# First head's bits placed by ScalarE and VectorE, scores over 76 rows, and an output tail with four banks

### What is the reference?

```python
# 1. attention in 16 heads (B=2, H=8, S=768, D=64), keys only of the same 6-bit hash bucket
q_bits = (q @ proj > 0); k_bits = (k @ proj > 0)
mask   = q_bucket[:, None] == k_bucket[None, :]
scores = where(mask, q @ k.T / 8, -1e9)
attn   = softmax(scores) @ v
# 2. token mixing x + (U V) x and an MLP (512 -> 2048 -> 512)
# 3. four causal experts (head size 64), two of them taken per token by a gate
for e in range(4):
    q, k, v = x @ wq[e], x @ wk[e], x @ wv[e]
    ye = softmax(causal(q @ k.T / 8)) @ v @ wo[e]
    out += gate[..., e] * ye
```

### What was edited?

The zero fills of rows 64 to 127 of `q_hb` and `k_lb` go, and the second score product reads 76 rows. The bits of head 0 are written by two ScalarE and two VectorE copies in place of four DMAs, and three filler products stand ahead of the first hash product in place of four. In the experts' tail the last head's first fold moves ahead of the second half's value products; the output tiles of batch 1 follow in a loop of their own, with four accumulator banks and four buffers; tiles 0 to 3 are turned once the first half of the heads' mix is there; the last tile is multiplied, copied and stored in two halves of 256 columns.

```diff
-            for rows in mask_rows[1:]:
-                last = nc.vector.memset(rows, 0.0)
-            last.then_inc(cast, 1)
             dve.wait_ge(made, 4)
...
-            nc.gpsimd.memset(mask_rows[0], 0.0).then_inc(zeroed, 1)
...
+    KB = D + 2 * NB
...
-                place_bits(0, 0)
                 for h in range(2):
                     next_loads(h, h)
...
-                        last = nc.tensor.matmul(psS[:, slot, c, 0:HALF], q_hb[p][:, q], k_lb[p][:, k],
+                        last = nc.tensor.matmul(psS[:, slot, c, 0:HALF], q_hb[p][0:KB, q], k_lb[p][0:KB, k],
                                                 start=False, stop=True)
...
-                    keep_busy(nc, 4, con, psO[:, 0, :])
+                    keep_busy(nc, 3, con, psO[:, 0, :])
                     pe.wait_ge(negated, 2)
                     hash_both(0, 0)
                     keep_busy(nc, 12, con, psO[:, 0, :])
...
                     nc.scalar.activation(k_hh[0][:], raw[0][:, S:2 * S], ACT.Copy).then_inc(first_k_rounded, 1)
+                    act.wait_ge(bits_made, 1)
+                    for c in range(2):
+                        nc.scalar.activation(q_hb[0][D:KB, c * HALF:(c + 1) * HALF], bits[c * D:c * D + 2 * NB, :],
+                                             ACT.Copy).then_inc(bits_placed, 16)
...
                     make_bits(0, 0)
+                    dve.wait_ge(bits_made, 1)
+                    for c in range(2):
+                        nc.vector.tensor_copy(k_lb[0][D:KB, c * HALF:(c + 1) * HALF],
+                                              bits[c * D + R:c * D + R + 2 * NB, :]).then_inc(bits_placed, 16)
                     dve.wait_ge(raw_in[0], 16)
...
-            return psS[:, t % 2, 0, :] if b == 1 else psT[:, place["y", b, t] % 2, :]
+            return psS[:, t % 2, t // 2 % 2, :] if b == 1 else psT[:, place["y", b, t] % 2, :]
+
+        def y_halves(tile):
+
+            if tile != late_tiles[-1]:
+                return [(y_bank(*tile), slice(0, C))]
+            return [(psS[:, 1, 0, 0:C // 2], slice(0, C // 2)), (psS[:, 0, 1, 0:C // 2], slice(C // 2, C))]
...
-                    pe.wait_ge(norm_done, 2 * (b + 1) * E)
+                    pe.wait_ge(norm_done, 2 * (b + 1) * E - (t < 4))
...
-                        pe.wait_ge(y_copied, count[use] - 2)
+                        pe.wait_ge(y_copied, count[use] - 4 + (tile == late_tiles[-1]))
...
+                transposes(END - 1, 4)
+                value_products(END - 1, 0)
+                transposes(END - 1, 5)
+                value_products(END - 1, 1)
+                fold(END - 1, 0)
+                value_products(END - 1, 2)
+                value_products(END - 1, 3)
+                turn_mixed(late_tiles[0])
+                turn_mixed(late_tiles[1])
+                fold(END - 1, 1)
+                for n, tile in enumerate(late_tiles):
+                    output(tile)
+                    if n + 2 < QT:
+                        turn_mixed(late_tiles[n + 2])
...
+                high(END - 1, 5)
+                copy_output(END - 1, 0)
+                copy_output(END - 1, 1)
+                split_mixed(late_tiles[0])
+                split_mixed(late_tiles[1])
+                for n, tile in enumerate(late_tiles):
+                    if n + 2 < QT:
+                        split_mixed(late_tiles[n + 2])
+                    copy_y(tile)
...
+                row_factors(END - 1)
+                low(END - 1, 5)
+                add_halves(END - 1, 0)
+                low_mixed(late_tiles[0])
+                add_halves(END - 1, 1)
+                for tile in late_tiles[1:]:
+                    low_mixed(tile)
```

More of the change, by code:

```diff
@@ L87, in split_mix, with build_constants @@
     return last
-def build_constants(nc, ctx, con, start_loads, mask_rows):
+def build_constants(nc, ctx, con, start_loads):
     made = ctx.enter_context(nc.semaphore("constants_made"))
@@ L95, in build_constants @@
     rounded = ctx.enter_context(nc.semaphore("identity_rounded"))
-    zeroed = ctx.enter_context(nc.semaphore("mask_rows_zeroed"))
     with nc.Block() as block:
@@ L111, in _ @@
                                     fill=-BIG, base=0, pattern=[[-1, P]], channel_multiplier=1).then_inc(made, 1)
-            pool.wait_ge(made, 4)
-            nc.gpsimd.memset(mask_rows[0], 0.0).then_inc(zeroed, 1)
-            pool.wait_ge(zeroed, 1)
         @block.vector
         def _(dve):
-            for rows in mask_rows[1:]:
-                last = nc.vector.memset(rows, 0.0)
-            last.then_inc(cast, 1)
             dve.wait_ge(made, 4)
@@ L128, in _ @@
             nc.vector.memset(con["one"][:], 1.0).then_inc(cast, 1)
-            dve.wait_ge(cast, 7)
+            dve.wait_ge(cast, 6)
             nc.vector.tensor_copy(con["rep"][:].rearrange("p (n r) -> p n r", r=R),
                                   con["fold"][:].unsqueeze(1).to_broadcast([P, 4, R])).then_inc(cast, 1)
-            dve.wait_ge(cast, 8)
+            dve.wait_ge(cast, 7)
         @block.scalar
@@ L267, in wait_q @@
                 eng.wait_ge(first_q_in, 16)
-        build_constants(nc, ctx, con, start_loads, [t[p][D:P, :].bitcast(F32) for p in range(2) for t in (q_hb, k_lb)])
+        build_constants(nc, ctx, con, start_loads)
         with nc.Block() as block:
@@ L1137, in expert_attention @@
     HEADS_E = B * E
+    YB = 4
     with ExitStack() as ctx:
@@ L1151, in expert_attention @@
         mixed_l = [sb(f"mixed_l{s}", [P, 2, P], F32R) for s in range(2)]
-        y = [sb(f"y_out{s}", [P, C]) for s in range(2)]
+        y = [sb(f"y_out{s}", [P, C]) for s in range(YB)]
         negmax = sb("enegmax", [P, 2, QT])
@@ L1177, in expert_attention @@
         y_copied = sem("y_copied")
-        y_sent = [sem(f"y_sent{s}") for s in range(2)]
+        y_sent = [sem(f"y_sent{s}") for s in range(YB)]
+        last_half_ready = sem("last_half_ready")
+        last_half_copied = sem("last_half_copied")
         routed = sem("routed")
@@ L1183, in out_tile @@
         def out_tile(h, j, back=0):
[L1185 to L1191, removed]
+            n = (h - E - 1) * QT + j - 1 - back
+            return (0, n) if 0 <= n < QT else None
+        steps = [(h, j) for h in range(HEADS_E) for j in range(QT)]
+        END = HEADS_E
         uses, late_uses = [], []
+        late_tiles = [(1, t) for t in range(QT)]
         in_step = {0: [("t", 1, 4), ("m",), ("y",)],
@@ L1202, in expert_attention @@
                  5: [("t", 0, 3), ("y",), ("m",)]}
-        for h, j in steps:
+        for h, j in steps + [(END, 0), (END, 1)]:
             for kind, *of in in_step[j]:
@@ L1207, in expert_attention @@
                 elif kind != "t" and out_tile(h, j, kind == "y"):
-                    b, n = out_tile(h, j, kind == "y")
-                    (late_uses if kind == "y" and b == 1 else uses).append((kind, b, n))
+                    uses.append((kind, *out_tile(h, j, kind == "y")))
+        for tile in late_tiles:
+            uses.append(("m", *tile))
+            late_uses.append(("y", *tile))
         place = {u: n for n, u in enumerate(uses)}
@@ L1309, in fold, with turn_mixed @@
                     last.then_inc(fold_done, 1)
-                def turn_mixed(h, j):
-                    tile = out_tile(h, j)
+                def turn_mixed(tile):
                     if tile is None:
@@ L1322, in turn_mixed, with output @@
                     last.then_inc(t_ready, 1)
-                def output(h, j):
-                    tile = out_tile(h, j, 1)
+                def output(tile):
                     if tile is None:
@@ L1331, in output @@
                         bank_free(pe, use)
-                    elif t < 2:
+                    elif t < 4:
                         pe.wait_ge(exp_done, 6 * HEADS_E)
                     else:
-                        pe.wait_ge(y_copied, count[use] - 2)
+                        pe.wait_ge(y_copied, count[use] - 4 + (tile == late_tiles[-1]))
                     pe.wait_ge(low_done, count[("m", b, t)])
[L1337 to L1340, removed]
+                    halves = y_halves(tile)
+                    for to, cols in halves:
+                        for c in range(2):
+                            for m, (x, w) in enumerate(((mixed_h, wo_h), (mixed_h, wo_l), (mixed_l, wo_h))):
+                                last = nc.tensor.matmul(to, x[t % 2][:, c, :], w[:, c, cols],
+                                                        start=(c == 0 and m == 0), stop=(c == 1 and m == 2))
+                        if to is not halves[-1][0]:
+                            last.then_inc(last_half_ready, 1)
                     last.then_inc(y_ready, 1)
@@ L1348, in _ @@
                         value_products(h - 1, 0)
-                        turn_mixed(h, j)
-                        output(h, j)
+                        turn_mixed(out_tile(h, j))
+                        output(out_tile(h, j, 1))
                     if j == 1:
@@ L1422, in copy_output, with split_mixed @@
```

(50 more changed lines are left out.)

### What does the profiler show before the change?

The page is one execution under the profiler, slowest core; times in us unless marked ns, Lnnn a source line. Parts: engine busy times, 40 slices in busy tenths (PEclk is TensorE's granted clock), DMA queues, the critical chain, the costliest instruction groups (busy, mean ns, idle before and its releaser), DMA issues. The chain is left out here.

```text
span 717.3 us, 11953 instructions
## 1 busy us (share of the span) xinstructions
PE 678.3 (95%) x3804; PEld 538.0 (75%) x3804; DVE 357.1 (50%) x829; ACT 392.7 (55%) x797; POOL 275.4 (38%) x245
## 2 busy tenths in 40 slices
PE   5899999999999989999999999999999899899986
PEld 3667667677676737888888888888888878788864
DVE  4778878778778736111121111211112768885671
ACT  3787777877777746323333333333334567666662
POOL 5445544455454021444544445444542013321210
PEclk9999999999999999999999999999999999999999
DMA  4213211122120792000000000000000000001102
GB/s 148 64 60 98 76 59 63 59 82 90 59 63 16 222 316 49 12 0 0 0 1 0 0 0 0 0 0 0 0 0 30 1 1 1 1 1 44 45 2 88
DMA packets 26875, 31.42 MB, mean 44 GB/s; under 512 B 9696, under 2 KB 20704, under 8 KB 26848
## 3 DMA queue, kind: packets, MB, share of 16 engines
q1 hardware_dynamic: 26848, 31.08, 13.8%
HBM read 26.75 MB, written 3.15 MB: 42 GB/s over the span
## 5 line engine op out<-in xcount | busy, mean ns | idle before, releaser
L910 DVE SCALAR_TENSOR_TENSOR hid_l<-psT,hid_h 128x512 fp32r<-128x512 f32 x48 | 33.2, 692 | 212.1 <-ACT hid_h L886 212.1
L443 ACT ACTIVATE probs<-psS,scale_bias 128x768 f32<-128x768 f32 x96 | 95.2, 992 | 37.7 <-DVE scale_bias L525 37.2
L934 POOL TENSOR_TENSOR w_l<-w_raw,w_h 128x512 fp32r<-128x512 f32 x48 | 62.0, 1291 | 134.5 <-ACT w_h L877 134.5
L515 DVE TENSOR_REDUCE negmax<-psS 128x1 f32<-128x768 f32 x96 | 91.6, 954 | 32.8 <-PE psS L350 28.8
L363 PE MATMUL psT<-ident,probs 128*128 128x128 f32 x576 | 83.5, 276 | 3.8 <-ACT pt L452 1.8
L877 ACT ACTIVATE w_h<-w_raw 128x512 fp32r (+1 forms) x48 | 30.3, 631 | 95.2 <-PE psS L843 95.2
L363 PEld LDWEIGHTS psT<-ident,probs 128*128 128x128 f32 x576 | 66.5, 141 | 20.6 <-issue 9.6
L349 PE MATMUL psS<-k_hh,q_lh 128*128 128x384 f32 x192 | 73.7, 384 | 7.2 <-ACT probs L443 2.8
L832 PE MATMUL psT<-x_h,w_h 128*128 x192 | 74.8, 390 | 0.7 <-DVEq L902 0.7
L832 PE MATMUL psT<-x_l,w_h 128*128 x192 | 74.8, 390 | 0.0
L832 PE MATMUL psT<-x_h,w_l 128*128 x192 | 74.8, 389 | 0.0
(11 more groups left out here) (192 smaller groups left out, 1388.3 us busy)
## 6 DMA issues: line engine op xcount, KB each, us to landing
raw<-qk SPq DMA_DIRECT2D x15, 768.0 KB, 4.6
w_raw<-w SPq DMA_DIRECT2D x16, 256.0 KB, 7.0
w_raw<-w SPq DMA_DIRECT2D x4, 1024.0 KB, 8.3
raw_v<-v_n SPq DMA_DIRECT2D x16, 192.0 KB, 2.3
out<-y_out SPq DMA_DIRECT2D x12, 256.0 KB, 2.0
raw<-qk SPq DMA_DIRECT2D x2, 384.0 KB, 3.4
q_hb<-bits SPq DMA_DIRECT2D x32, 18.0 KB
k_lb<-bits SPq DMA_DIRECT2D x32, 18.0 KB
```

What stands on the lines that cost most here:

```text
L443: nc.scalar.activation(probs[j % 3][:].rearrange("p (c n) -> p c n", c=2), psS[:, score_slot(p, j), :, 0:HALF], ACT.Exp, bias=scale_bias[: ...
L515: nc.vector.tensor_reduce(negmax[:, p, j:j + 1], psS[:, score_slot(p, j), :, 0:HALF], AXIS.XY, ALU.max, negate=True).then_inc(rowmax_ready, 1)
L934: nc.gpsimd.tensor_tensor(w2_l[s][:].rearrange("p a b -> p (a b)"), w2_raw[:, f, :], w2_h[s][:].rearrange("p a b -> p (a b)").bitcast(F32) ...
```

### How fast was the old version?

| what | us |
|---|---|
| median of 3 runs (716.94 to 719.36) | 718.4 |
| time of the profiled execution | 719.22 |
| its span | 717.3 |
| TensorE busy | 678.3 (95%) |
| VectorE busy | 357.1 (50%) |
| ScalarE busy | 392.7 (55%) |
| GpSimd busy | 275.4 (38%) |
| `tri`, the last constant that GpSimd makes, complete at | 1.88 |
| first instructions of the block behind the constants at | 4.79 |
| first fold of the last expert head begins at | 697.98 |

### What did the forecast say?

TensorE, 95% busy, was taken to bound the kernel nearly everywhere. The terms 3.6 + 2.0 + 2.9 + 0.2 make 8.7 us, less 0.6 for the clock: 718.4 - 8.1 = 710.3 us, range 707.8 to 713.3.

### Did it help?

The edit saved 0.87% of the run time.

| what | before | after |
|---|---|---|
| median of 5 runs | 719.36 us (716.94 to 721.15) | 712.2 us (710.88 to 714.95) |
| ratio, 95% interval | | 0.9913 (0.9885 to 0.9942) |
| time and span of the profiled execution | 719.22, 717.3 | 710.88, 709.0 |

The change took 7.2 us off the median and 8.3 us off the profiled span; the profiled execution of after is the fastest of its five, and the others took up to 714.95 us.

What follows compares the result with a forecast made beforehand.

Steps and rivals of the forecast that it cites:

- The start: Ahead of the first scores: no zero fills, bits copied by ScalarE and VectorE, one filler less; 3.6 us off.
- the twelve filler products: Before the first scores: this chain of 3.46 us ends last, at about 10.3, after the bits near 9.3.
- the earlier block: At the start: without VectorE's zero fills the next block begins about 1.35 us earlier, near 3.45.
- the filler less: At the start: one filler product fewer moves the filler chain up by 0.5 us.
- The earlier first output: Output tail: with the fold ahead of the second half's products, first output product near 700.0, not 701.96; 2.0 us.
- The faster tail: First output product to last copy: 9.4 us of tiles and transposes instead of 12.3; 2.9 us off.
- two waits for an accumulator bank: Output tail: TensorE's two bank waits go, part of the 2.9 us shared with the clock.
- The clock's part: Output tail: clock granted at 0.66 behind the wait; if it still falls, 1.6 of the 2.9 us are lost.
- That the clock might still fall: Output tail: 0.6 us taken off the summed gain of 8.7 us as a reserve for a falling clock.
- Halving the last copy and store: End of the output tail: copying and storing the last tile in halves gives 0.2 us.
- The way to the other side: Score products: 76-row ones disturb weight loads, 0.045 us on 192 pairs gives back 8.6, for 718.9; no own chance stated.

Runs made afterwards that it cites:

- tail part alone: The kernel before with only the change's output-tail edits (order, banks, buffers), the start left as before: 713.8 us, ratio 0.9932 to the kernel before.

### Why was the prediction right, and where it was off?

The forecast was 710.3 us, range 707.8 to 713.3: 8.1 us off 718.4. Measured were 712.2, 7.2 off 719.36; two of the five executions, at 714.2 and 715.0, lie above the range. The mechanism held in the main: TensorE is busy for 95% of the kernel, and time came off ahead of the first scores and behind the last expert head. The main cause of the gain is the tail: in the two profiles it is 5.07 us shorter and the first scores come 3.23 us earlier, while the work in between takes the same time to 0.04 us. The times agree, though their intervals overlap: with the new tail alone the kernel ran at a ratio of 0.9932, with the new start alone at 0.9958, with both at 0.9913.

**The start, forecast at 3.6 us, was 3.23 in the profile and in most others less was left of it.** The forecast had the twelve filler products end last, at 10.3, with a duration of 3.46 us read from the kernel before. They did end last and the scores began at 10.68, but the same twelve took 4.48 us, 1.02 more. That is the term mis-sized in the profiled execution. A slip hid part of it: by the forecast's own terms (begin at 8.28 and take 3.46, less 1.35 for the earlier block and 0.5 for the filler less) the fillers end at 9.9, and no term gives the other 0.4 us, so that the start came out near the forecast is partly luck. What the forecast lacked is what ends last elsewhere: with the bits placed by VectorE, its casts and its split of k now stand where GpSimd begins to scale the second head's q, and that time hangs on a load. In four further profiles with the new start (the start alone, two banks, the fold behind the products, nine fillers) the GpSimd product stood beside VectorE's work of itself: the split took 2.10 to 2.13 us in place of 0.95, and the first scores began between 10.6 and 12.5 us. One GpSimd product added at that place brought the same on: casts and split took 4.25 us in place of 2.42, and the scores came at 11.8. In these five the granted clock also fell to 0.5, the lower of TensorE's two levels (1.2 GHz), for several microseconds in head 0, which cost 0.5 to 1.4 us up to the third head. It fell as well with the bits by DMA and with the new tail alone (0.7 and 0.9 us), where VectorE's delay does not hold up the scores, so that the delay causes the fall is not shown. In the worst of the five (the one with two banks in the tail) the third head's hash product began at 28.75, and 28.80 was the kernel before: all of the start's lead was gone. This is a likely reason why the medians differ by 7.2 us and the two profiled spans by 8.3, and not the only one, since the middle of the kernel differs between executions too (662.3 to 666.3 us from the third head's hash product to the last head); it is argued from single profiles and was not timed by itself.

The Trainium skill, "SBUF — State Buffer", section "Who interferes with whom", says that a VectorE instruction with two SBUF inputs contends with a GpSimd instruction that reads SBUF, over ports that the two engines share and that only one can hold at a time. The traces agree: 2.10 us against 0.95, the split ending 0.8 to 0.9 us behind GpSimd's product.

**The earlier first output, forecast at 2.0 us, was 1.86.** With the last head's first fold (its turning by TensorE) back behind the value products it came 1.47 us later. The remaining 0.4 goes with the first tile's turn, which now waits for half of the last head's mix only and stands ahead of the second fold; this was not tried alone.

**The faster tail, forecast at 2.9 us, was 2.77, but not for the reason given.** The forecast took six tiles and four pairs of transposes for 9.4 us (its terms add up to 9.3; measured 9.52) and gave the rest to two waits for an accumulator bank and to the clock. The clock's part is right: before, fourteen products and transposes took 4.81 us, most of them at a grant of 0.5, and 3.25 after at 1.00, so 1.6 us. The step that failed is the bank waits. The trace of the kernel before has one wait of TensorE behind the first output product, which held the chain up for 1.0 us, and its bank had been free for 2 us by then; what came last was the tile's own low part from VectorE. More banks were not what ended it: with two banks and two buffers and the new order the tiles kept their pace of 1.6 us, and the tail lost only 0.67 us, with the last tile no longer halved. What ended the wait is the order: each tile is now turned and split while the one before it is multiplied. The right sum for this part was so far luck.

**That the clock might still fall** had a reserve of 0.6 us. In the tail it never fell with the fold ahead: in eight profiles of the new tail with that order the grant stayed at 1.00, and seven of them took the same 19.5 to 19.6 us from the last head's first transpose that waits for VectorE to the end; the eighth is the one with two banks, 20.3. With the fold behind, in one profile, it fell at once (grant 0.57 over 4 us), for 1.57 us. The place of that one fold, 0.66 us of work, is there worth 3.0 of the tail's 5.07 us.

**Halving the last copy and store,** forecast at 0.2 us, gave 0.44 from the last copy's start to the end (2.61 us against 3.05).

**The way to the other side,** that 76-row products disturb the weight loads and cost 0.045 us a pair, is out: they took 339 ns against 337, and the 128-row products between them 385 against 384.

### What carries over to other kernels?

Where the last stage hands a result through four engines, put the piece of TensorE work that feeds the other engines ahead of work that nobody waits for; it shortens the wait, and here the clock held with the shorter wait, which was worth as much again. Before adding banks or buffers against a wait, check for each semaphore of the wait when it was met, since the releaser that a trace names is only the last to come, and look at what stood in the queue ahead of it: here the order was the limit, and two banks were enough. When work moves onto VectorE at the start of a kernel, see what GpSimd does in that window and what starts it; if a load starts it, one profile shows only one of the cases.

### What was not expected of the hardware?

- VectorE's split (64x768, both inputs in SBUF) took 0.94 to 0.95 us where no GpSimd product had begun well before it, and 2.10 to 2.15 beside GpSimd products of 1.46 to 1.63 us. GpSimd's own products wait too: in the kernel before, one begun within 0.01 us of the split took 2.28 us, and the split 0.94.
- The second head's load, issued at 3.4 us in every kernel with the new start, landed at times over 2 us apart: where it released GpSimd, the product began anywhere from 8.01 to 10.36 us.
- The same twelve fillers at the kernel's start took from 2.94 to 4.52 us while the record gives a grant of 1.00 for the stretch. What sets their pace is not explained by the granted clock, and no run here settles it.
- In head 0 the grant stayed at 1.00 in the kernel before, with a wait of TensorE of 2.17 us ahead of the first scores, and fell to 0.5 with the same start in the tail part alone, with a wait of 2.67 us; it fell as well where the wait was 0.36 us. The wait ahead of the scores alone does not decide it.
